# Attention, top-1 experts and a gated product: the first gathered tile is turned between the constant products

**Profiler page.** One profiled execution on the slowest core, in us unless ns is written; L12 is line 12 of the kernel. 1 busy time (PEld: TensorE's weight loads), 2 busy tenths in 40 slices (PEclk: granted clock), 3 DMA queues, 4 the chain that ended last, 5 costly groups with the idle time before them and its releaser, 6 DMA issues.

```text
span 618.6 us, 11408 instructions
## 1 busy us (share of the span) xinstructions
PE 579.7 (94%) x3876; PEld 533.5 (86%) x3878; DVE 425.3 (69%) x1188; ACT 318.8 (52%) x782; POOL 341.5 (55%) x416
## 2 busy tenths in 40 slices
PE   8999999993359999999999999999999999999996
PEld 5888888872229999999999999999999999999984
DVE  4889889868835777677985666747746656656663
ACT  4788788742205776677775544534534424424410
POOL 5212111210013502268886999997997898687623
PEclk9999999995559999999999999999999999999999
DMA  9994261505012875666662222212222322210102
GB/s 189 273 193 103 52 189 28 163 28 161 2 54 69 285 228 190 228 227 222 225 218 97 74 69 74 98 57 82 68 69 69 127 87 93 69 57 12 35 2 102
DMA packets 87668, 72.14 MB, mean 117 GB/s; under 512 B 39992, under 2 KB 74808, under 8 KB 87608
## 3 DMA queue, kind: packets, MB, share of 16 engines
q1 hardware_dynamic: 83360, 64.63, 35.4%
q0 software_dynamic: 1920, 6.29, 3.0%
q10 hardware_dynamic: 2328, 0.46, 0.4%
HBM read 65.08 MB, written 6.29 MB: 115 GB/s over the span
## 4 chain that ended last, share of the span: by engine, by line
PE 83%; DVE 9%; POOL 4%; issue 2%; ACT 2%; DVEq 0%; ACTq 0%; POOLq 0%
PE psum L1906 12%; PE psum L1985 9%; PE psum L1988 9%; PE psum L1987 9%; PE psum L1724 7%; PE psum L1907 6%; PE psum L1900 5%; PE psum L1901 5%; PE psum L1899 5%; PE psum L1681 4%; PE psum L1702 3%; PE psum L1658 2%; DVE above L1371 2%; PE psum L1653 2%; DVE w_lo L1121 1%
## 5 line engine op out<-in xcount | busy, mean ns | idle before, releaser
L789 POOL TENSOR_TENSOR w_lo<-w_raw,w_hi 128x512 fp32r<-128x512 f32 x96 | 109.7, 1178 | 24.1 <-ACT w_hi L1014 24.1
L1906 PE MATMUL psum<-h_hl,w_hi 128*128 128x384 f32 x256 | 75.9, 365 | 0.6 <-DVE h_hl L1539 0.2
L1906 PE MATMUL psum<-x_hl,w_hi 128*128 128x384 f32 x256 | 73.8, 360 | 0.3 <-DVE x_hl L1506 0.3
L1987 PE MATMUL psum<-x_hl,w_hi 128*128 128x384 f32 x216 | 72.3, 334 | 0.0
L872 ACT ACTIVATE w_hi<-w_raw 128x1024 fp32r<-128x1024 f32 (+1 forms) x72 | 69.1, 960 | 0.0
L1121 DVE TENSOR_TENSOR w_lo<-w_raw,w_hi 128x1024 fp32r<-128x1024 f32 x44 | 65.0, 1478 | 0.0
L1634 DVE TENSOR_TENSOR o_acc<-psum,o_acc 128x512 f32<-128x512 f32 x60 | 41.3, 690 | 34.1 <-PE psum L1901 34.0
L1907 PE MATMUL psum<-h_hl,w_lo 128*128 128x192 f32 x256 | 64.3, 251 | 0.0
L1907 PE MATMUL psum<-x_hl,w_lo 128*128 128x192 f32 x256 | 64.2, 251 | 0.0
L1985 PE MATMUL psum<-x_hl,w_hi 128*128 128x384 f32 x168 | 56.3, 335 | 0.4 <-POOL w_lo L789 0.4
L1985 PE MATMUL psum<-t_first,w_hi 128*128 128x384 f32 x168 | 56.3, 335 | 0.0
(11 more groups left out here) (232 smaller groups left out, 1525.9 us busy)
## 6 DMA issues: line engine op xcount, KB each, us to landing
w_raw<-in_moe_w_dram SPq DMA_DIRECT2D x32, 1024.0 KB, 5.3
w_raw<-in_moe_w_a_dram SPq DMA_DIRECT2D x12, 512.0 KB, 3.7
w_raw<-in_moe_w_b_dram SPq DMA_DIRECT2D x12, 512.0 KB, 3.5
w_raw<-in_moe_w_out_dram SPq DMA_DIRECT2D x12, 512.0 KB
k_raw<-in_k_dram SPq DMA_DIRECT2D x16, 192.0 KB, 4.4
v_sb<-in_v_dram SPq DMA_DIRECT2D x16, 192.0 KB, 3.7
xs_scratch<-x_rows SPq DMA_DIRECT2D x8, 384.0 KB, 3.8
q_raw<-in_q_dram SPq DMA_DIRECT2D x14, 192.0 KB, 4.4
```

The costliest lines, as they stand in the source:

```text
L789: return nc.gpsimd.tensor_tensor(out_t, t, hi_t.bitcast(f32), ALU.subtract)
L1906: nc.tensor.matmul(bk[:, 0:2 * CAP], lhs_hi, rhs_both, start=first, stop=False)
L1987: nc.tensor.matmul(o, w_h, t_lo[:, t, :], start=False, stop=False, skip_group_check=True)
```

**Starting point.**

| what | value |
|---|---|
| time, median of 3 runs | 619.98 us (619.61 to 621.54) |
| the profiled execution: its own time | 620.31 us |
| the profiled execution: span of the trace | 618.6 us |
| TensorE (PE) busy | 579.7 us, 94% of the span |
| VectorE (DVE) busy | 425.3 us, 69% |
| ScalarE (ACT) busy | 318.8 us, 52% |
| GpSimd (POOL) busy | 341.5 us, 55% |
| mean granted TensorE clock | 0.965 of full speed |
| chain that ended last | PE 83%, DVE 9%, POOL 4%, issue 2%, ACT 2% |

**Computes.**

```python
def reference(q, k, v, w_gate, w1, w2, w_a, w_b, w_out):
    # attention with 4 sink keys and a window of 128; batch 2, 8 heads, 768 positions, head_dim 64
    x = attention(q, k, v)                      # as rows: N = 1536 tokens x 512
    # each expert takes at most N/8 = 192 tokens, in the order of the sorted gate logits
    logits = x @ w_gate                         # 512 x 8
    assigned = greedy(np.argsort(-logits.flatten()), cap=192)
    for e in range(8):
        mask = assigned == e
        out[mask] = np.maximum(x[mask] @ w1[e], 0.0) @ w2[e]   # 512 x 1024, 1024 x 512
    a, b = out @ w_a, out @ w_b                 # 512 x 1536 each
    return (a * b) @ w_out                      # 1536 x 512
```

**Patch.** Before, twelve constant products run, then the transposes of tile 0 and of tile 1 follow one another, then five more constant products. After it, eight constant products run, then the transposes of tile 0, two constant products, the transposes of tile 1, and the five. Two constant products fewer are run in all. What they write, bank 0, the banks of the tiles (4 and 5) and all waits are as before.

```diff
@@ -1889,9 +1889,10 @@
                                                ident[:])
                 last.then_inc(xs_ready, 1)
 
-            spinning(12, bank[0])
-            for s in range(2):
-                turn_x(s, 4 + s)
+            spinning(8, bank[0])
+            turn_x(0, 4)
+            spinning(2, bank[0])
+            turn_x(1, 5)
             spinning(5, bank[6])
 
             def product(o, lhs_hi, lhs_lo, rhs_hi, rhs_lo, first, final):
```

**Forecast.** TensorE's queue order was taken to bound the kernel where the change acts. The first tile gives 0.8 us, but the second then binds, so the sum is -0.7: 619.98 - 0.7 = 619.3 us, range 618.2 to 620.8.

**Effect.** The kernel needs nearly the same time, 0.21% less.

| | before | after |
|---|---|---|
| median | 620.33 us (619.35 to 622.16, 14 runs) | 619.27 us (618.47 to 621.00, 14 runs) |
| ratio after to before | | 0.9979, 95% interval 0.9969 to 0.9988 |
| profiled execution: own time, span | 620.31 us, 618.6 us | 619.79 us, 618.1 us |

The kernel became 0.2% faster: 1.06 us by the medians, 0.7 to 1.9 us by the interval of the ratio, which also holds the ratio of the medians, 0.9983. The forecast was 619.3 us, 0.7 us less than the 619.98 us that the median of the first three runs had given.

A forecast was written before the change was run, and what follows sets the result against it.

The forecast's parts named there:

- The rows have long landed: Ahead of tile 0's transposes: gathered rows are already in, 0.73 MB moved by 182.0 us where a tile is 0.26 MB.
- The transposes of tile 0 run at half clock: Tile 0's four transposes start 1.3 us earlier, take up to 1.2 us; tile in PSUM at 183.05, 0.8 us earlier.
- The clock rises where it did: TensorE's clock rises near 182.8 us as before, so two products between the tiles run at full clock, 0.21 us each.
- Tile 1 now binds: Second tile's transposes end 0.4 us earlier; ScalarE's and VectorE's pieces follow, first product at about 185.0 instead of 185.70.
- The gain is carried to the end: After the first product TensorE is busy without a gap for 90 us, so the 0.7 us gain stays: 619.3 us.
- The time on the other side: Clock rise some 3 us later: about 621.5 us; few tenths late: 620.3; slower by over 0.3% given 0.08.

**Why the prediction was right.**

The forecast was 0.7 us less, by an earlier start of the first expert, and the time fell by 1.06 us (620.33 to 619.27, ratio 0.9979, interval 0.9969 to 0.9988). **The main cause of the gain is that the first expert's first product starts 0.64 us earlier after the first constant product**: 7.12 and 7.09 us in two traces of the kernel before, 6.56 and 6.37 in two after the change. From there to the end of the last product both take the same, 426.48 and 426.47 us in the mean of two. Counted from the issue of the first gather the product is 0.87 us earlier (9.08 and 9.50 before, 8.50 and 8.34 after), but 0.23 us of this lies ahead of the change: in one trace of the kernel before the constant products began 0.45 us later than in the other.

That 619.3 us was met to 0.03 us is luck. It was counted from a median of three runs, 619.98 us, 0.35 below that of fourteen, and the gain came out 0.36 us larger than forecast; the two cancel.

The 0.64 us has two parts:

- **The order hides tile 0's copies, 0.37 us.** Before, ScalarE's copy of tile 0 and VectorE's two pieces in a row lay between the transposes and the first product: 1.39 and 1.40 us from the last transpose's end in two traces. After the change tile 0 is copied while TensorE still has constant products and tile 1's transposes, and 1.03 and 1.02 us are left. With ten constant products and then both tiles it was 1.40; with eight, tile 0, four and tile 1 it was 1.03. So this part comes from the order and not from the count. It does need the five constant products behind tile 1 to run at 2.4 GHz: with none ahead of the tiles these ran at 1.2 GHz and 1.58 us lay there.
- **Two constant products fewer stand ahead of tile 1, 0.27 us.** Tile 1's last transpose ends 5.73 and 5.69 us after the first constant product before, 5.53 and 5.35 after. The clock rose 0.35 us later in the mean after the change (4.75 and 4.38 us after the first constant product, against 4.25 and 4.18). The two traces of the changed kernel show what this costs: 0.37 us later made the first product 0.18 us later, half of it. With the same rise this part would be about 0.45 us and the whole 0.82. This sum is worked out, not run.

The new order isn't needed for the gain. With eight constant products ahead and then both tiles, the order of before with four constant products fewer, the first product came 6.29 us after the first constant product and the ratio to before was 0.9978. The two constant products between the tiles held up the changed kernel for 0.64 and 0.46 us in its two traces, and what they help to hide is 0.37 us. With the new order and all twelve constant products (eight, tile 0, four, tile 1) the ratio was 0.9992 (0.9981 to 1.0003), and no gain is shown.

The steps of the prediction, one by one:

- *The rows have long landed when tile 0 is turned.* Right, by 1.7 us. With no constant product ahead the transposes waited for the gathers until 3.59 us after the first issue (tile 0) and 5.79 us (tile 1), the landing of each; after the change they start 5.33 and 6.87 us after it.
- *The transposes of tile 0 run at half clock and take up to 1.2 us, and the tile is in PSUM 0.8 us earlier.* Right: they took 1.06 us, and ScalarE's copy of tile 0 began 4.49 and 4.48 us after the first constant product against 5.33 and 5.29.
- *The clock rises where it did, and the two products between run at 2.4 GHz, 0.21 us each.* This step failed. The rise was at 183.80 and not at 182.8, and the two took 0.85 us together; in a second trace 0.67. Why is open. The five traces with fewer than twelve constant products ahead of the first transpose all have a later rise (4.38 to 5.24 us after the first constant product) than the two with twelve (4.25 and 4.18), so the transposes or the count may have a part. But with ten constant products ahead, where all ran as before for 4.24 us, the rise still came only at 4.75. It also varies in one kernel. The Trainium skill, "TensorE: Matmul & The Clock Gate", Part 1 (the clock gate), says that what watches the engine runs freely, so that the point of the rise varies from run to run; the two traces of the changed kernel, 4.75 and 4.38 us, agree.
- *Tile 1 now binds, by ScalarE's piece and VectorE's.* Right in the copies (0.38 and 0.42 us), and half of the truth: the five constant products behind tile 1 end level with them, at 185.65 where the first product starts at 185.60. They were left out of the sum. Had the copies been shorter, they would have capped the gain. In the second trace VectorE's two pieces ran in a row (1.11 us for both), so its copy of tile 0 ends level as well.
- *The gain is carried to the end.* Right on average, and blurred by an effect that the sum didn't have: the experts' products have two paces. In some stretches a product of 128x384 takes 364 ns and in others 359, and the rest of the kernel after the first product took 426.23 to 427.05 us in seven traces. Each of the two kernels was seen with either pace between 256 and 292 us, so this belongs to the execution and not to the change. The first pair of traces had the slow pace in the kernel before and the fast one after, and suggested 0.42 us of a gain that isn't the change's.
- *The time on the other side: a rise some 3 us later makes it 621.5 us, one that is late by a few tenths 620.3.* The first didn't happen. The second did, 0.1 to 0.6 us late, and the time was 619.27 us: the price was too high, as 0.37 us of delay cost 0.18 us. Without any constant product ahead, the rise came 1.7 us behind the first product, which started 0.60 us earlier than in the first trace before; half of the 1.7 us was lost again at half clock, and the time was that of before (ratio 0.9999, 0.9990 to 1.0008). In that trace the rest took 427.79 us, 1.3 more than the mean of before; what lies beyond the half of 1.7 us isn't traced to a cause.

What stays open: the interval of the time begins at 0.7 us, so the 0.64 us of the traces lies just below it and the 0.82 us of equal rises within it, and two traces of each kernel can't decide between them; whether the change itself makes the clock rise later; why the constant products begin 1.96 us after the gather's issue in one execution and 2.41 in another of the same kernel; and what sets the pace of the products.

**What to carry to other kernels.**

When several tiles pass through TensorE, ScalarE and VectorE ahead of the first product, filler work that still runs when the rows have landed delays the whole chain. Here twelve such products were too many: eight were as good with two more between the tiles (0.9979) as without them (0.9978). Taking all of them away won nothing (0.9999), as the clock then rose too late. For the same number ahead of the last tile, the copies of the first tile disappear beside the filler and the second tile's transposes when the first is turned earlier (0.37 us here), even if its transposes run at half clock; but try first whether the filler between the tiles can go. Sum the filler behind the last tile as well, since an engine's queue can end level with the copies that are being waited for. For gains below 1 us in 620, measure from an event just ahead of the change, and profile each kernel twice before putting a difference between two traces down to the change.

**What the runs showed of the hardware.**

- The rise of TensorE's clock from 1.2 to 2.4 GHz fell 4.2 to 5.2 us after the first constant product in seven traces with eight to twelve of them ahead, and differed by 0.37 us between two traces of one kernel, and by 0.07 us between two of another. With none ahead, TensorE ran four transposes, a gap of 1.08 us, four more, five constant products and the expert's first ones, and the rise came at 187.23, 6.6 us after the first transpose (180.66). Between two traces of one kernel, a rise 0.37 us later made the first product 0.18 us later.
- The same pairs of products (128x384 and 128x192, fp32r) ran at two steady paces without any idle time in the rows: 284 and 290 ns from one pair to the next. In the first trace of the kernel before, the slow pace began behind four transposes at 254.54 and ended at a wait of 0.23 us before 295.95.
- A gather of 128 rows of 2 KB was seen by TensorE 3.59 us after its issue, and the next, issued 1.46 us later, 4.33 us after its own.
